# One product with identity and gate columns side by side, and the first group's inputs made during attention's last batch

## What was changed

Two things are changed. First, three transposes by the identity for each 128 tokens, and a later product of 12 matmuls with the gate's 9 columns, become three matmuls whose moving operand `turner` holds the identity's 128 columns and the gate's 9 columns for that third of the channels. ScalarE copies the rows and, in a second instruction, 27 partial logits; VectorE adds the three parts. GpSimd builds `turner` once. Second, the loads of the coefficients, of the gate's weights and of the first group's `xT`, its rounding and splitting, and the small arithmetic on the coefficients move out of the rational phase into attention: the loads behind attention's own loads on SyncE's queue, the arithmetic into the first chunks of the last batch. The wait for attention's last stores moves from attention's end to the engines that need it.

```diff
@@ attention, SyncE
             load_k(1)
+            ahead["load_coef"](sp)
...
             batches(step)
+            for n in range(2):
+                sp.wait_ge(x_stored[n], (NC // 2 + 1) * 32)
+            ahead["load_x0"](sp, ahead["x0_loaded"])
             if weights:
                 weights["load_w_in"](sp)
@@ attention, ScalarE
                     copy_outputs(i, c)
+                    if c == 0 and not follow:
+                        ahead["coef_scalar"](act)
+                        act.wait_ge(k_ready, B)
+                        act.wait_ge(ahead["x0_loaded"], 16)
+                        ahead["round_x0"](act, ahead["x0_rounded"])
...
             batches(step)
-            for n in range(2):
-                act.wait_ge(x_stored[n], (B * (NC // 2) + 1) * 32)
@@ attention, VectorE
                 mask(i, 2)
+                if not follow:
+                    ahead["coef_vector"](dve)
+                    dve.wait_ge(ahead["x0_rounded"], 1)
+                    dve.wait_ge(transposed, B * 2 * NG)
+                    ahead["split_x0"](ahead["x0_ready"])
                 split_weights(0)
@@ the moved pieces
+    def round_x0(act, rounded):
+        nc.scalar.copy(xT_hi[0], xT).then_inc(rounded, 1)
+    def split_x0(ready):
+        nc.vector.tensor_tensor(xT_lo[0], xT, xT_hi[0].bitcast(f32), ALU.subtract).then_inc(ready, 1)
+    def coef_scalar(act):
+        act.wait_ge(coef_loaded, 6 * 16)
+        nc.scalar.activation(coef[:, 4:6], coef[:, 4:6], ACT.Abs).then_inc(coef_ready, 1)
+        act.wait_ge(coef_ready, 2)
+        nc.scalar.activation(root[:, 1:2], root[:, 0:1], ACT.Ln).then_inc(coef_ready, 1)
+        act.wait_ge(coef_ready, 3)
+        nc.scalar.activation(root[:, 1:2], root[:, 1:2], ACT.Exp, scale=0.5).then_inc(coef_ready, 1)
@@ rational, GpSimd, before its first group
+            ahead["wait_stored"](pool)
             nc.gpsimd.memset(rows[:, :, :, :].rearrange("p a t r -> p (a t r)"), 0.0).then_inc(token_ready, 1)
...
+            pool.wait_ge(gate_loaded, 2 * KD * 16)
+            nc.gpsimd.tensor_copy(turner[:, :, 0:P], ident[:, :].unsqueeze(1).broadcast_to([P, KD, P]))
+            nc.gpsimd.tensor_copy(turner[:, :, P:TURN], wg[:, :, :]).then_inc(turner_ready, 1)
@@ rational, ScalarE, copy_rows
-                nc.scalar.copy(rows[:, par, t, 0:DM], pX[:, 0:DM]).then_inc(rows_copied, 1)
+                turned = pX[:, 0:KD * TURN].rearrange("p (k c) -> p k c", k=KD)
+                nc.scalar.copy(rows[:, par, t, 0:DM].rearrange("p (k d) -> p k d", k=KD), turned[:, :, 0:P])
+                nc.scalar.copy(parts[:, t, :, :], turned[:, :, P:TURN]).then_inc(rows_copied, 1)
@@ rational, VectorE, choose
-                dve.wait_ge(logits_ready, n + 2)
-                logits = pX[:, 0:TT * (NE + 1)].rearrange("p (t e) -> p t e", t=TT)
+                dve.wait_ge(rows_copied, (n + 1) * TT)
+                link(V.tensor_reduce(logits, parts.rearrange("p t k c -> p t c k"), AXIS_X, ALU.add))
@@ rational, TensorE
                 for k in range(KD):
-                    last = T.transpose(pX[:, k * P:(k + 1) * P], x2T[:, k, t * P:(t + 1) * P], ident[:, :])
+                    last = T.matmul(pX[:, k * TURN:(k + 1) * TURN], x2T[:, k, t * P:(t + 1) * P], turner[:, k, :],
+                                    start=True, stop=True)
                 last.then_inc(rows_transposed, 1)
-            def logits(n):
-
-                pe.wait_ge(rows_copied, (n + 1) * TT)
-                for t in range(TT):
-                    for k in range(KD):
-                        last = T.matmul(pX[:, t * (NE + 1):(t + 1) * (NE + 1)], x2T[:, k, t * P:(t + 1) * P], wg[:, k, :],
-                                        start=(k == 0), stop=(k == KD - 1))
-                last.then_inc(logits_ready, 1)
...
-                    if route and f == ROUTE_LOGITS:
-                        logits(n - 1)
```

More of the change, by code:

```diff
@@ L178, in _weights, with _rational_inputs, sb, sem @@
                 seen=rounded_seen)
-def _attention_phase(nc, q, k, v, a_re, a_im, x_cols, arena, consts, weights):
+def _rational_inputs(nc, ctx, arena, weights, x_cols, a, b_, w_gate, w_skip, stores):
+    f32, f32r = mybir.dt.float32, mybir.dt.float32r
+    DM, N = x_cols.shape
+    NE = w_gate.shape[1]
+    KD = DM // P
+    GT = 512
+    FREE0, FREE1, FREE2 = weights["free"]
+    def sb(name, shape, dt=f32):
+        return ctx.enter_context(nc.sbuf_tensor(name, shape, dt))
+    def sem(name):
+        return ctx.enter_context(nc.semaphore(name))
+    coef = sb("coef", [P, 6])
+    root = sb("root", [P, 3])
+    wg = sb("wg", [P, KD, NE + 1])
+    xT = arena("xT", FREE0, [KD, GT])
+    xT_hi = [arena(f"xT_hi{n}", FREE2 + n * KD * GT, [KD, GT], f32r) for n in range(2)]
+    xT_lo = [arena("xT_lo0", FREE1, [KD, GT], f32r), arena("xT_lo1", FREE2 + 2 * KD * GT, [KD, GT], f32r)]
+    x2T = arena("x2T", FREE1 + KD * GT, [KD, GT])
+    quad_at = FREE2 + 3 * KD * GT
+    coef_loaded = sem("coef_loaded")
+    gate_loaded = sem("gate_loaded")
+    coef_ready = sem("coef_ready")
+    x0_loaded = sem("x0_loaded")
+    x0_rounded = sem("x0_rounded")
+    x0_ready = sem("x0_ready")
+    x_stored = [sem(f"x_stored{n}") for n in range(2)]
+    def wait_stored(eng):
+        for n in range(2):
+            eng.wait_ge(x_stored[n], (stores + 1) * 32)
+    def load_coef(sp):
+        for n in range(4):
+            sp.dma_start(coef[:, n:n + 1], a[n:n + 1].unsqueeze(0).broadcast_to([P, 1])).then_inc(coef_loaded, 16)
+        for n in range(2):
+            sp.dma_start(coef[:, 4 + n:5 + n], b_[n:n + 1].unsqueeze(0).broadcast_to([P, 1])).then_inc(coef_loaded, 16)
+        with nc.allow_non_contiguous_dma(reason="the gate's weights, once"):
+            for k in range(KD):
+                sp.dma_start(wg[:, k, 0:NE], w_gate[k * P:(k + 1) * P, :]).then_inc(gate_loaded, 16)
+                sp.dma_start(wg[:, k, NE:NE + 1], w_skip[k * P:(k + 1) * P].unsqueeze(1)).then_inc(gate_loaded, 16)
+    def load_x0(sp, loaded):
+        sp.dma_start(xT, x_cols[:, 0:GT].rearrange("(k p) t -> p k t", p=P)).then_inc(loaded, 16)
+    def round_x0(act, rounded):
[9 more added lines that the diff above has]
+        nc.scalar.activation(root[:, 1:2], root[:, 1:2], ACT.Exp, scale=0.5).then_inc(coef_ready, 1)
+    def coef_vector(dve):
+        V = nc.vector
+        dve.wait_ge(coef_ready, 1)
+        V.tensor_scalar(root[:, 0:1], coef[:, 5:6], TINY, None, ALU.max).then_inc(coef_ready, 1)
+        dve.wait_ge(coef_ready, 4)
+        V.reciprocal(root[:, 2:3], root[:, 1:2]).then_inc(coef_ready, 1)
+        dve.wait_ge(coef_ready, 5)
+        V.scalar_tensor_tensor(root[:, 2:3], root[:, 2:3], coef[:, 5:6], root[:, 1:2],
+                               ALU.mult, ALU.add).then_inc(coef_ready, 1)
+        dve.wait_ge(coef_ready, 6)
+        V.tensor_scalar(root[:, 2:3], root[:, 2:3], 0.5, None, ALU.mult).then_inc(coef_ready, 1)
+    return dict(coef=coef, root=root, wg=wg, xT=xT, xT_hi=xT_hi, xT_lo=xT_lo, x2T=x2T, quad_at=quad_at,
+                coef_ready=coef_ready, gate_loaded=gate_loaded, x0_loaded=x0_loaded, x0_rounded=x0_rounded,
+                x0_ready=x0_ready, x_stored=x_stored, wait_stored=wait_stored, load_coef=load_coef, load_x0=load_x0,
+                round_x0=round_x0, split_x0=split_x0, coef_scalar=coef_scalar, coef_vector=coef_vector)
@@ L189, in _attention_phase @@
+def _attention_phase(nc, q, k, v, a_re, a_im, x_cols, arena, consts, weights, ahead):
     f32 = mybir.dt.float32
@@ L307, in _attention_phase @@
         state_ready = sem("state_ready")
-        x_stored = [sem(f"x_stored{n}") for n in range(2)]
+        x_stored = ahead["x_stored"]
         act_step = sem("act_step")
@@ L912, in _, with _sequential_phase @@
             T.matmul(pY[0:1, 0:1], least[:, 0:1], causal[:, P - 1:P], start=True, stop=True).then_inc(range_summed, 1)
-def _sequential_phase(nc, q, k, v, a_re, a_im, x_cols, consts):
+def _sequential_phase(nc, q, k, v, a_re, a_im, x_cols, consts, ahead):
     f32 = mybir.dt.float32
@@ L961, in _sequential_phase @@
         segments = sem("s_segments")
+        again_loaded = sem("s_again_loaded")
+        again_rounded = sem("s_again_rounded")
+        again_ready = sem("s_again_ready")
         block = ctx.enter_context(nc.Block())
@@ L971, in _ @@
             with sp.If(is_bad(sp)):
+                ahead["wait_stored"](sp)
                 with sp.Fori(0, S // TS) as s:
@@ L989, in _ @@
                     sp.sem_inc(segments, 1)
+                ahead["load_x0"](sp, again_loaded)
         @block.scalar
@@ L1008, in _ @@
                     nc.scalar.activation(t1[:, :, :], t1[:, :, :], ACT.Exp, scale=-1.0).then_inc(inverted, 1)
+                act.wait_ge(again_loaded, 16)
+                ahead["round_x0"](act, again_rounded)
         @block.vector
@@ L1024, in _ @@
             with dve.If(is_bad(dve)):
+                ahead["wait_stored"](dve)
                 link(V.tensor_copy(pick[:, :], ident[:, 0:BH]))
@@ L1071, in _ @@
```

(78 more changed lines are left out.)

## What the kernel has to compute

```python
# attention with a gated state, S = 768 steps for 4 batches x 8 heads, D = 48
new_re, new_im = ar * S_re - ai * S_im, ar * S_im + ai * S_re
S_re, S_im = new_re + outer(k[t], v[t]), new_im
y[t] = q[t] @ S_re
# rational layer, x: 3072 x 384, w_in: 384 x 2048, w_out: 2048 x 384
h = x @ w_in
g = (a[0] + a[1]*h + a[2]*h**2 + a[3]*h**3) / (1 + abs(b[0])*abs(h) + abs(b[1])*h**2 + 1e-6)
x2 = g @ w_out
# routing to one of 8 experts, for tokens with x2 @ w_skip > 0
logits = x2 @ w_gate
e = argmax(logits);  gate = softmax(logits)[e]
out = x2 + gate * (relu(x2 @ w1[e]) @ w2[e])      # else out = x2
```

## Baseline

| what | value |
|---|---|
| median of 3 runs | 947.91 us |
| the profiled execution | 946.96 us |
| its span in the profile | 945.3 us |
| mean granted clock of TensorE | 0.897 of full speed |
| PE busy | 677.5 us (72%) |
| DVE busy | 721.4 us (76%) |
| ACT busy | 562.6 us (60%) |
| POOL busy | 329.8 us (35%) |

### Profiler output for the unedited kernel

How to read it: one execution, slowest core, us unless ns; L and a number is a source line. 1 busy time by engine, 2 the same in 40 slices (tenths; PEclk the granted TensorE clock), 3 DMA queues, 4 the chain that set the end, 5 groups by cost and what they waited for, 6 DMA issues and landing times. The chain is left out here.

```text
span 945.3 us, 11819 instructions
## 1 busy us (share of the span) xinstructions
PE 677.5 (72%) x3962; PEld 567.6 (60%) x3963; DVE 721.4 (76%) x1032; ACT 562.6 (60%) x884; POOL 329.8 (35%) x316
## 2 busy tenths in 40 slices
PE   0001269557866866954999999999998999999940
PEld 0001168547755855943887877776786787777630
DVE  4999987998999595444878688768769877876741
ACT  5041573358254336635888868877877886886510
POOL 0000026004500000022656547546645754754611
PEclk9999977778777878987999999999999999999965
DMA  7200311250023005621001001001000000000011
GB/s 250 100 0 0 150 51 44 91 146 30 18 60 116 18 17 131 221 68 34 1 1 34 35 1 34 1 35 35 1 33 6 28 33 1 1 1 34 0 68 38
DMA packets 49859, 46.46 MB, mean 49 GB/s; under 512 B 29760, under 2 KB 44608, under 8 KB 47616
## 3 DMA queue, kind: packets, MB, share of 16 engines
q1 hardware_dynamic: 37920, 40.14, 13.0%
q10 hardware_dynamic: 9984, 4.72, 2.1%
q0 software_dynamic: 1888, 0.81, 0.3%
HBM read 34.62 MB, written 15.79 MB: 53 GB/s over the span
## 5 line engine op out<-in xcount | busy, mean ns | idle before, releaser
L1313 POOL TENSOR_TENSOR quad<-quad,hsq 128x512 f32<-128x512 f32 x96 | 124.9, 1301 | 140.3 <-ACT hsq L1374 140.2
L1305 POOL TENSOR_TENSOR g_lo<-g,g_hi 128x512 fp32r<-128x512 f32 x96 | 127.6, 1329 | 50.3 <-ACT g_hi L1399 50.3
L1487 DVE SCALAR_TENSOR_TENSOR num<-g,coef,pR 128x512 f32<-128x512 f32 x96 | 71.7, 747 | 94.8 <-ACT pR L1393 92.6
L1640 PE MATMUL pH<-xT_hi,w_in_hi 128*128 128x512 f32 x288 | 116.0, 403 | 32.9 <-DVE xT_lo L1594 18.8
L1656 PE MATMUL pA<-g_hi,w_out_hi 128*128 128x512 f32 x288 | 119.3, 414 | 6.0 <-DVE x2T L1507 4.3
L1658 PE MATMUL pA<-g_hi,w_out_lo 128*128 128x512 f32 x288 | 116.7, 405 | 0.0
L1657 PE MATMUL pA<-g_lo,w_out_hi 128*128 128x512 f32 x288 | 116.6, 405 | 0.0
L1641 PE MATMUL pH<-xT_lo,w_in_hi 128*128 128x512 f32 x288 | 114.0, 396 | 0.0
L1642 PE MATMUL pH<-xT_hi,w_in_lo 128*128 128x512 f32 x288 | 113.3, 393 | 0.0
L1373 ACT ACTIVATE quad<-pH,coef 128x512 f32<-128x512 f32 x96 | 66.1, 688 | 69.7 <-PE pH L1642 69.7
L890 PE MATMUL pT<-ident,tilde 128*96 128x128 f32 x192 | 35.9, 349 | 78.3 <-DVE tilde L705 29.7
(11 more groups left out here) (213 smaller groups left out, 1588.8 us busy)
## 6 DMA issues: line engine op xcount, KB each, us to landing
qin<-in_q_dram SPq DMA_DIRECT2D x4, 1152.0 KB, 8.2
vt<-in_v_dram SPq DMA_DIRECT2D x24, 192.0 KB, 4.1
kin<-in_k_dram SPq DMA_DIRECT2D x4, 1152.0 KB, 5.2
x_cols<-xout ACTq DMA_DIRECT2D x48, 96.0 KB, 2.1
out_dram<-rows SPq DMA_DIRECT2D x6, 768.0 KB, 3.5
xT<-x_cols SPq DMA_DIRECT2D x5, 768.0 KB, 4.3
are<-in_a_re_dram SPq DMA_DIRECT2D x3, 1152.0 KB, 5.2
aim<-in_a_im_dram SPq DMA_DIRECT2D x3, 1152.0 KB, 7.6
```

What stands on the lines that cost most here:

```text
L1305: nc.gpsimd.tensor_tensor(g_lo[:, f % RG, :], g[:, f % RG, :], g_hi[:, f % RG, :].bitcast(f32), ALU.subtract).then_inc(g_split, 1)
L1313: nc.gpsimd.tensor_tensor(quad[:, t, :], quad[:, t, :], hsq[:, t, :], ALU.add).then_inc(quad_ready, 1)
L1487: scaled = mark(V.scalar_tensor_tensor(top_, g[:, e % RG, :], coef[:, 0:1], r, ALU.add, ALU.mult))
L1640: T.matmul(pH[f % 2][:, :], w_in_hi[:, k, fs], xT_hi[:, par, k, :], start=(k == 0), stop=False)
```

## Forecast, written ahead of the run

TensorE was taken to set the pace in mid-group and to wait for inputs at the start. Gains of 10.3 + 10 + 2 = 22 us or a little more gave 925 us, range 917 to 934 us.

## Timing with the edit

The kernel now needs 2.9% less time.

| | before | with the change |
|---|---|---|
| median | 946.58 us (4 runs, 944.65 to 950.44) | 920.07 us (4 runs, 916.16 to 926.65) |
| ratio | | 0.9709, 95% interval 0.9661 to 0.9757 |
| the profiled execution | 946.96 us | 926.65 us |
| its span | 945.3 us | 924.9 us |
| mean granted clock | 0.897 | 0.892 |

The kernel is 26.5 us faster by medians. The profiled execution of after happens to be the slowest of its four, 20.3 us under its counterpart of before.

What follows compares the result with a forecast made beforehand.

Steps and rivals of the forecast that it cites:

- the two main mechanisms: Routing groups: what leaves TensorE's stream leaves the time; start of the rational phase: about 13.5 us of idle TensorE go.
- what VectorE costs: Routing units: VectorE, which rests while the logits run, is pressed harder; 1.5 us taken off the gain.
- what delays the first group: First unit of the rational phase: waits about 1.5 us for GpSimd, whose preparation has become longer.
- 10 us at the start: Start of the rational phase: about 13.5 us of idle go, less some 2.3 us and about 1.5 us; net 10 us.
- 10.3 us in the routing groups: Five routing groups: 5 x (2.6 - 1.6) + 4 x 1.7 = 11.8 us, less 1.5 us for VectorE.
- 2 us at the end: Last group's end: the logits' 5.29 us go, longer products and copies give back about 3 us; 2 us gained.
- What the run of narrow passes cost: Each group: 24 logit passes take 2.6 us; the clock of 0.57 behind them costs 1.7 us more in four of five.
- The price of the new product: Per 128 tokens: six passes at 0.108 us, 0.65 us instead of 0.24 us; four times a group, 1.6 us more.
- attention's last batch: Attention's end: rounding, 1.4 us, and ScalarE's wait for VectorE in the coefficients delay it by some 2.3 us together.

## Looking back

### Why the prediction was right, and where its terms missed

The prediction was 925 us, with 917 to 934 us; 920.07 us was measured. It had the two main mechanisms right and their sum somewhat small. Two smaller steps were wrong, what VectorE costs and what delays the first group, and one of these helped the total by luck. It forecast 10 us at the start, 10.3 us in the routing groups and 2 us at the end. The traces give 12.6, 13.9 and 1.0 us.

**The main cause, in two halves of about the same size.** First, TensorE no longer waits at the start of the rational phase for inputs made there: from the end of attention to the first product 18.8 us became 3.2 us. With this half alone, the transposes and logits being those of before, the time was 0.9835 of before's. Second, the gate's 24 narrow passes no longer stand in a run of their own. With the new product alone, the inputs being made where they were, the time was 0.9867 of before's. The product of the two is 0.9704; the whole change measured 0.9709, which is closer than the intervals (about 0.006 on either side of each) can promise.

**What the run of narrow passes cost.** The claim was 2.6 us of TensorE's stream a group, and 1.7 us more because the granted clock falls behind it, in four groups of five. Near in both: the unit that held the run took 8.37 us and now takes 4.19 us, of which 2.6 us are the passes and 1.6 us the clock. In the first routing group, where the clock didn't fall at all, the unit took 6.87 us. That the clock follows the place of the passes and not their number was shown by spreading them: the same 24 passes a group, six behind the transposes of each 128 tokens, left the clock at 1.00, and the unit that had held the run took 4.18 us. In the traces of the two kernels that have the run, the clock fell behind it in 8 of 10 routing groups; in the four kernels without it, in none of 20. Why it held in the first routing group of both was not tried. The two levels are 2.4 GHz (matmuls of 512 columns 0.23 us apart) and 1.2 GHz (0.42 us apart). The Trainium skill, page TensorE: Matmul & The Clock Gate, section What's actually happening, says that half rate is the default state and activity releases it. The trace agrees at the phase's start: TensorE had waited for over 3 us, and the first products run at half rate (granted clock 0.50). Behind the run the granted clock was 0.50 from 621.39 to 624.80 us although TensorE had been busy without a gap: first with the 9-column passes, which ended at 621.03 us, then with matmuls of 512 columns.

**The price of the new product.** The claim was 0.108 us a pass, the price of the passes of 9 columns, since the weights are the same block. Six passes with 137 columns hold TensorE for 0.61 us (592.32 to 592.93), 0.102 us each, and a unit grows by 0.38 us where 0.41 us were forecast. The fair comparison is with six passes of 9 columns, in the kernel that spreads them: 0.59 us (592.61 to 593.20). So at full clock the 128 columns of the identity cost almost nothing over the 9 of the gate. That the loading of the weights sets the spacing is the likely reading, as the weights are the same; no run varied them. The Trainium skill, page TensorE: Matmul & The Clock Gate, section LDWEIGHTS (loading the stationary operand), puts a load at its number of columns divided by 1.2 in ns, which is 107 ns for 128 columns. The trace's 98 to 108 ns a pass are near it.

**VectorE pressed harder: the term with the wrong sign.** The prediction took 1.5 us off in all, as VectorE loses the rest that it had during the logits. Measured, the groups gained 2.1 us beyond the sum of TensorE's terms: unit 9 gave 4 x 4.17 + 2.7 = 19.4 us, the longer products took 20 x 0.38 = 7.6 us, and the groups are 13.9 us shorter. The later units show it. Unit 12 grew from 5.99 to 6.65 us in all five groups; but units 13 and 14 shrank from 5.16 and 5.55 us to 4.19 and 5.02 us in four of them. The lost rest is not what lengthens unit 12: with the passes spread and no partial logits to add, that rest (4.8 us of idle VectorE behind the run) is gone as well, and unit 12 took 6.00 us.

What moves these units is a collision of VectorE with GpSimd. In one group of before, then in the same group with the change:

```profile
718.50 1.29 POOL L1305 TENSOR_TENSOR g_lo<-g,g_hi 128x512 fp32r<-128x512 f32 x1 [1.96 <-ACT g_hi L1399]
718.51 1.30 DVE L1549 COPY rows<-token 128x4 uint32 x1
```

```profile
705.02 0.17 DVE L1625 COPY rows<-token 128x4 uint32 x1
705.10 1.29 POOL L1397 TENSOR_TENSOR g_lo<-g,g_hi 128x512 fp32r<-128x512 f32 x1 [2.62 <-ACT g_hi L1491]
```

The same copy takes 0.17 us when it starts 0.08 us ahead of GpSimd's instruction, and 1.30 us when it starts 0.01 us behind it. In the routing groups of the six traces 113 of VectorE's short instructions, normally 0.16 to 0.2 us, took over 0.9 us. All of them started while GpSimd ran such an elementwise instruction, and all ended 0.02 to 0.05 us behind its end; none has an operand in PSUM. No short instruction of that kind took its usual time when over 0.25 us of GpSimd's were left, while 44 that read PSUM did. Where the copy above was caught, in 8 of the 30 groups, unit 13 took 5.12 to 5.16 us and unit 14 5.54 to 5.55 us. In the other 22, the last group of the kernel before among them, the two took 4.18 to 4.20 us and 5.00 to 5.02 us. So about 1.5 us in each of four groups came from which of two engines started first, and that is luck. Unit 12 fits the same reading: with the whole change one more instruction is caught ahead of the ranks, for 1.30 us in unit 10, and the parts are added there too; the two were not taken apart.

**The start.** The claim was that 13.5 us of the idle time go, against 2.3 us lost in attention's last batch and 1.5 us in the first unit, which would wait for GpSimd's longer preparation. 15.6 us went. Most of the missing part is a wait that the change moves and to which the prediction gave no price: ScalarE held attention's end until its last stores had landed. With only that wait put back, 4.33 us pass from the end of attention to the next phase, without it 2.65 us. The last batch lost 1.3 us rather than 2.3 us. The detour of ScalarE through the coefficients and the cast took 3.8 us there (396.41 to 400.25), so most of it fell into slack. The first group lost 1.7 us, near the 1.5 us of the claim, but by another cause: GpSimd was free at 431.63 us, 0.1 us behind the moment when the first unit's input for it was ready. The clock returned 5.6 us behind the first product, where it had taken 3.2 us before, and it was down once more from 438.3 to 441.7 us. With the store wait put back, and the same work for GpSimd, the clock returned after 4.6 us and stayed up, and the first group took 66.0 us, against 67.0 us with the whole change and 65.3 us before it. So about 1.0 of the 1.7 us goes with the clock in this comparison of single traces.

**The end.** The claim was that the logits' 5.29 us go and about 3 us come back. Here the size was off. Four transposes with their copies had taken 4.5 us (900.28 to 904.74); the four sets of six passes with theirs took 8.5 us (880.09 to 888.56), and the sum of the parts took 0.3 us. The passes were priced at full clock, 0.65 us for six, but the clock fell to 0.50 at 882.0 us, between the waits for ScalarE's copies, and the later sets held TensorE 1.46 to 1.74 us where the first had held it 0.94 us. So 1.0 us was left of the 2 us.

### What to carry to other kernels

A run of matmuls with few columns costs twice, once in the stream and once in the clock behind it. Put such passes between wide matmuls, or give the same weights more columns: six passes with 137 columns took 0.61 us here, six with 9 columns 0.59 us. Before an operand is prepared at a phase's start, look for a place in the last part of the phase before; and look at which waits stand at the border between phases for all engines, when only some need them. And when a change shifts VectorE's short instructions by a fraction of a microsecond, look at which of them now start while GpSimd runs: here each one caught cost 1.1 us of VectorE's time.

### What the runs showed of the hardware that was not expected

VectorE's short instructions without an operand in PSUM waited for the end of an elementwise instruction that GpSimd had begun, 113 times out of 113 in the six traces (the lines above).

The clock in attention, which the change leaves nearly alone in its first three batches, differs between executions by more than some of the effects above. The third batch, from one load of SyncE to another, took 61.4 to 61.7 us in three of the six traces (the kernel before, the one with the new product alone, the one with the store wait put back) and 67.5 to 67.6 us in the other three. Windows of that batch, first of the whole change, then of the kernel with the store wait back:

```profile
315.00:320.00 5.00, 5.00 (x36) 4.40 (x35) 3.99 (x20) 1.08 (x2) 0.00 (x0) 0.50 0.00 2
320.00:325.00 5.00, 5.00 (x27) 5.00 (x27) 2.87 (x13) 0.95 (x2) 0.00 (x0) 0.50 0.16 39
325.00:330.00 5.00, 5.00 (x48) 4.39 (x46) 0.57 (x1) 1.08 (x2) 0.00 (x0) 0.60 0.01 3
```

```profile
315.00:320.00 5.00, 5.00 (x33) 4.76 (x33) 2.22 (x7) 0.96 (x2) 0.00 (x0) 0.50 0.01 2
320.00:325.00 5.00, 5.00 (x58) 4.70 (x55) 4.21 (x24) 1.96 (x4) 0.00 (x0) 0.99 0.16 39
325.00:330.00 5.00, 4.67 (x59) 4.24 (x55) 2.21 (x5) 1.39 (x4) 0.00 (x0) 1.00 0.17 42
```

TensorE is busy in both, but in one it keeps the lower clock until about 329 us. The four runs of the changed kernel fit this: the mean granted clock was 0.904, 0.901, 0.897 and 0.892 in those of 916.16, 917.65, 922.48 and 926.65 us. Effects of a few microseconds can't be read from single times of this kernel; the same units of the rational phase, by contrast, agree within 0.1 us in nearly all groups and traces.
